# Token mixing written as Strassen's seven block products

### What does this kernel compute?

```python
def _moe_ref(x, w_theta, w_tok_r, w_tok_i, w_ch):
    theta = x @ w_theta
    zr, zi = x * np.cos(theta), x * np.sin(theta)
    yr = np.einsum('ts,bsd->btd', w_tok_r, zr)
    yi = np.einsum('ts,bsd->btd', w_tok_i, zi)
    u = x + yr + yi
    return u + np.maximum(u @ w_ch, 0.0)
def reference(...):
    x = attention(q, k, v)             # 2 x 768 x 512
    x = _moe_ref(x, ...)
    h = gelu(x @ w_in)                 # 1024 columns: u, v
    v_s = einsum('ts,bsd->btd', w_sg, layernorm(v) * g_ln) + b_sg
    return x + (u * v_s) @ w_out
```

### Which lines change?

The mix of both batches becomes one product of 2 x 2 blocks: the weights' blocks are halves of the tokens, the right operand's are a half of the source tokens by a batch, and real and imaginary parts lie one after the other along the sum (6 tiles of 128). Seven products of 6 tiles and 4 banks are made in the order 1, 2, 6, 5, 7, 3, 4; in PSUM some are added to the banks of an earlier one, and each is added to x (four parts, by half and batch). VectorE makes the differences of z (`t1` to `t4`), GpSimd and an accumulating load the sums of weight blocks (`s1`, `s2`, `s3_s4`). ScalarE writes a weight block twice, rounded (high) and as its negative (low), and a DMA issued by GpSimd adds the raw block onto the negative; 21 such jobs replace the 12 splits of token weights. Five more staging buffers lie where w_theta was. The second batch now goes first in the later phases. ScalarE's order at the end of the attention stage changes too: the first jobs and the splits of tiles 2 to 4 stand between the steps of the last chunk. VectorE's order there is as before.

```diff
--- before.py
+++ after.py
...
+        def buffer(n):
+            return stage[:, n, :] if n < STAGE else spare[:, n - STAGE, :]
...
+        PRODUCTS = (
+            (1, 0, 0, True, A11, 2, (0, 0)),
+            (2, 1, 4, True, A12, 2, (0, 0)),
+            (6, 2, 0, False, S2S1, 1, (0, 1)),
+            (5, 3, 4, True, S2S1, 1, (1, 1)),
+            (7, 0, 0, False, S3S4, 1, (1, 1)),
+            (3, 1, 4, False, S3S4, 1, (0, 1)),
+            (4, 2, 0, False, A22, 2, (1, 0)),
+        )
...
+        def z(k, second, b):
+            part = (zr, zi)[k // (CHUNKS // 2)]
+            return part[:, b * CHUNKS + second * (CHUNKS // 2) + k % (CHUNKS // 2), :]
...
+        def right(product, k):
+            r = len(ring_tiles) + k
+            return {1: (z(k, 0, 0), z_made(k, 0, 0)),
+                    2: (z(k, 1, 0), z_made(k, 1, 0)),
+                    6: (ring_raw[:, r % RING, 1, 0:D], (t2_ready, k + 1)),
+                    5: (z(k, 0, 0), (t1_ready, k + 1)),
+                    7: (z(k, 0, 1), (t3_ready, k + 1)),
+                    3: (z(k, 1, 1), z_made(k, 1, 1)),
+                    4: (z(k, 1, 0), (t4_ready, k + 1))}[product]
...
-                    if p.name in ("mix", "sg"):
-                        w_hi, w_lo = ((wtok[:, k, 0, :], wtok[:, k, 1, :]) if p.name == "mix"
-                                      else (wsg_hi[:, k, :], wsg_lo[:, k, :]))
...
+                        mm = pe.matmul(banks[p.bank0 + n][:, 0:cols], still[a], move[w],
+                                       start=(k == 0 and j == 0 and (p.name != "mix" or p.fresh)),
+                                       stop=(k == p.k - 1 and j == 2), skip_group_check=(p.name == "mix"))
...
                 def wait_tile(k):
                     pe.wait_ge(split_lo, p.tile0 + k + 1)
-                    if p.b == 0:
+                    if p.name == "mix":
+                        pe.wait_ge(*filled(p.job0 + k // p.per_job))
...
+            def operand(job):
+
+                raw = buffer(JOB_BUF[job]).rearrange("p (a t) -> p a t", a=2)
+                if job < S2S1 or job >= A22:
+                    act.wait_ge(*loads[load_of_job[job]][3])
+                elif job < S3S4:
+                    act.wait_ge(s2_ready, job - S2S1 + 1)
+                else:
+                    act.wait_ge(s4_ready, job - S3S4 + 1)
+                if job == A12:
                     act.wait_ge(y_done, NCH)
-                if n == YDEAD:
+                if job == S2S1:
                     act.wait_ge(zr_ready, NCH)
                     act.wait_ge(zi_ready, NCH)
+                if job == S3S4:
+                    act.wait_ge(bank_full, phases[1].full0 + DT)
+                if job == A22:
+                    act.wait_ge(bank_full, phases[2].full0 + DT)
+                act.activation(aop_places(job, 0), raw, ACT.Copy)
+                act.activation(aop_places(job, 1), raw, ACT.Copy, scale=-1.0).then_inc(aop_hi_ready, 1)
...
             for i in range(NCH + 2):
                 if 1 <= i <= NCH:
@@ -612,24 +737,32 @@
                     cosine(i - 3)
                 if i >= 2:
                     to_whole(i - 2)
-                if 3 <= i < 3 + PRE:
-                    split_weight(i - 3)
+                if 3 <= i < 3 + CHUNKS // 2:
+                    operand(A11 + i - 3)
                 if i == NCH - 2:
                     for r in range(EARLY):
                         split(r)
-            for n in range(PRE, YDEAD):
-                split_weight(n)
+                if i == NCH:
+                    operand(A12)
+                    split(EARLY)
+                    operand(A12 + 1)
+                    split(EARLY + 1)
+            operand(A12 + 2)
+            split(EARLY + 2)
             sine(NCH - 1)
             cosine(NCH - 1)
 
-
-
-            r, n_split = EARLY, YDEAD
-            mix_over = phases[B].tile0 + AHEAD
+            then = {8: (S2S1, S2S1 + 1), 10: (S2S1 + 2, S2S1 + 3), 11: (S2S1 + 4,), 12: (S2S1 + 5,),
+                    18: (S3S4,), 19: (S3S4 + 1,), 20: (S3S4 + 2,), 21: (S3S4 + 3,), 22: (S3S4 + 4,), 23: (S3S4 + 5,),
+                    26: (A22,), 28: (A22 + 1,), 30: (A22 + 2,)}
+            r, n_split = EARLY + 3, first["ch"]
+            mix_over = phases[MIXES].tile0 + AHEAD
             for p, until in zip(phases, split_until):
                 while r < until:
                     split(r)
-                    if n_split < first["in_v"] or r >= mix_over and n_split < first["sg"]:
+                    for job in then.get(r, ()):
+                        operand(job)
...
+            def t1(k):
+
+                dve.wait_ge(*z_made(k, 0, 1))
+                dve.wait_ge(split_lo, k + 1)
+                dve.tensor_tensor(z(k, 0, 0), z(k, 0, 1), z(k, 0, 0), ALU.subtract).then_inc(t1_ready, 1)
+
+            def t2(k, r):
+
+                dve.wait_ge(*used(r - RING))
+                dve.wait_ge(t1_ready, k + 1)
+                dve.wait_ge(*z_made(k, 1, 1))
+                dve.tensor_tensor(ring_raw[:, r % RING, 1, 0:D], z(k, 1, 1), z(k, 0, 0), ALU.subtract).then_inc(t2_ready, 1)
+
+            def t4(k, r):
+
+                dve.wait_ge(t2_ready, k + 1)
+                dve.wait_ge(split_lo, CHUNKS + k + 1)
+                dve.tensor_tensor(z(k, 1, 0), z(k, 1, 0), ring_raw[:, r % RING, 1, 0:D], ALU.subtract).then_inc(t4_ready, 1)
+
+            def t3(k):
+
+                dve.wait_ge(t1_ready, k + 1)
+                dve.tensor_tensor(z(k, 0, 1), z(k, 1, 1), z(k, 0, 1), ALU.subtract).then_inc(t3_ready, 1)
...
                 while r < until:
+                    product, k = r // CHUNKS, r % CHUNKS
+                    if product == 2:
+                        t2(k, r)
+                        t4(k, r)
+                        dve.wait_ge(t4_ready, k + 1)
                     split(r)
+                    if r in (7, 8):
+                        for n in range(3):
+                            t1(3 * (r - 7) + n)
+                    if product == 3:
+                        t3(k)
...
                     if p.name == "mix":
-                        dve.tensor_tensor(xs, banks[n][:, 0:HALF], xs, ALU.add).then_inc(dve_evac, 1)
+                        if p.earlier:
+                            dve.wait_ge(dve_evac, p.earlier.evac0 + n + 1)
+                        dve.tensor_tensor(xs, banks[p.bank0 + n][:, 0:HALF], xs, ALU.add).then_inc(dve_evac, 1)
...
+            def operand_low(job):
+
+                raw = buffer(JOB_BUF[job]).rearrange("p (a t) -> p a t", a=2)
+                pool.wait_ge(aop_hi_ready, job + 1)
+                if job >= LOWS:
+                    pool.wait_ge(*filled(job - LOWS))
+                pool.dma_start(aop_places(job, 1), raw, accum_op=ALU.add).then_inc(aop_filled[job % LOWS], 16)
+
+            def s1(k):
+
+                w = buffer(S2S1_BUF[k])
+                pool.wait_ge(*loads[load_of_job[S2S1 + k]][3])
+                pool.dma_start(w[:, HALF:S], tok_rows(k, 1)[:, HALF:S], accum_op=ALU.add).then_inc(s1_summed[k], 16)
+
+            def s2(k):
+
+                w = buffer(S2S1_BUF[k])
+                pool.wait_ge(s1_summed[k], 16)
+                pool.tensor_tensor(w[:, 0:HALF], w[:, HALF:S], w[:, 0:HALF], ALU.subtract).then_inc(s2_ready, 1)
+
+            def s3_s4(k):
+
+                w, v = (buffer(n) for n in S3S4_BUF[k])
+                pool.wait_ge(*loads[load_of_job[S3S4 + k]][3])
+                pool.tensor_tensor(w[:, 0:HALF], w[:, 0:HALF], w[:, HALF:S], ALU.subtract).then_inc(s3_ready, 1)
+                pool.wait_ge(*loads[load_of_right[k]][3])
+                pool.tensor_tensor(v[:, 0:HALF], v[:, 0:HALF], v[:, HALF:S], ALU.subtract).then_inc(s4_begun, 1)
+                pool.wait_ge(s3_ready, k + 1)
+                pool.wait_ge(s4_begun, k + 1)
+                pool.tensor_tensor(w[:, HALF:S], v[:, 0:HALF], w[:, 0:HALF], ALU.add).then_inc(s4_ready, 1)
 
...
+                if 3 <= i < 3 + CHUNKS // 2:
+                    operand_low(A11 + i - 3)
                 if i >= 3:
                     real(i - 3)
-            for n in range(PRE, YDEAD):
+            s1(0)
+            for n in range(CHUNKS // 2):
+                operand_low(A12 + n)
+            s2(0)
+            real(NCH - 1)
+            for k in range(1, CHUNKS):
+                s1(k)
+            for k in range(CHUNKS):
+                operand_low(S2S1 + k)
+                if k + 1 < CHUNKS:
+                    s2(k + 1)
+            s3_s4(0)
+            for k in range(CHUNKS):
+                if k + 1 < CHUNKS:
+                    s3_s4(k + 1)
+                operand_low(S3S4 + k)
+            for n in range(CHUNKS // 2):
+                operand_low(A22 + n)
+            for n in range(first["ch"], first["sg"]):
                 split_weight(n)
-            real(NCH - 1)
-            for n in range(YDEAD, first["sg"]):
-                split_weight(n)
-            norm_factors(0)
...
```

(147 more changed lines are left out.)

44 lines of the change are left out of this document (21 added, 23 removed).

### Where does the old version spend its time?

How to read it: one execution, slowest core, us unless ns; L and a number is a source line. 1 busy time by engine, 2 the same in 40 slices (tenths; PEclk the granted TensorE clock), 3 DMA queues, 4 the chain that set the end, 5 groups by cost and what they waited for, 6 DMA issues and landing times.

```text
span 378.2 us, 6028 instructions
## 1 busy us (share of the span) xinstructions
PE 368.4 (97%) x2490; PEld 344.6 (91%) x2490; DVE 182.3 (48%) x265; ACT 131.4 (35%) x213; POOL 112.2 (30%) x82
## 2 busy tenths in 40 slices
PE   5799999999999999999999999999999999999996
PEld 4677787778999999999999998898899999999996
DVE  3547884665697243211454451552360238267514
ACT  1356765668563201111141422355227111202100
POOL 2644984622898300000033510129015000000000
PEclk9699999999999999999999999999999999999999
DMA  8865464530253200000012220006000000000314
GB/s 289 310 258 170 119 210 121 180 129 0 85 164 117 83 29 0 0 2 0 2 28 85 84 83 2 0 2 166 28 2 0 2 0 0 3 1 2 132 36 166
DMA packets 15292, 29.21 MB, mean 77 GB/s; under 512 B 1824, under 2 KB 4000, under 8 KB 15264
## 3 DMA queue, kind: packets, MB, share of 16 engines
q1 hardware_dynamic: 14688, 28.19, 23.0%
q10 hardware_dynamic: 576, 0.63, 0.5%
HBM read 25.67 MB, written 3.15 MB: 76 GB/s over the span
## 4 chain that ended last, share of the span: by engine, by line
PE 91%; issue 3%; POOL 2%; DMA 2%; ACT 1%; DVE 0%; ACTq 0%; POOLq 0%
PE bank L445 55%; PE ypair L445 19%; PE bank L420 8%; PE ypair L394 3%; PE bank L353 2%; DMA k_in<-in_k 2%; PE bank L368 1%; PE bank L407 1%; PE ypair L384 1%; POOL ks L823 1%; POOL qs L811 1%; POOL zr L830 0%; ACT ring L583 0%; DVE am L684 0%; ACT whole L556 0%
## 5 line engine op out<-in xcount | busy, mean ns | idle before, releaser
L445 PE MATMUL bank<-wtok,ring 128*128 128x384 f32 x432 | 78.6, 334 | 0.0
L445 PEld LDWEIGHTS bank<-wtok,ring 128*128 128x128 f32 x432 | 75.3, 188 | 0.1
L445 PE MATMUL bank<-wsg_hi,ring 128*128 128x384 f32 x144 | 38.3, 334 | 0.0
L836 POOL TENSOR_TENSOR win_lo<-stage,win_hi 128x512 fp32r<-128x512 f32 x8 | 13.2, 1660 | 74.6 <-ACT win_hi L599 74.6
L702 DVE TENSOR_TENSOR ring<-x,ring 128x768 fp32r<-128x768 f32 x16 | 17.8, 1117 | 31.9 <-ACT ring L583 31.9
L583 ACT ACTIVATE ring<-x 128x768 fp32r<-128x768 f32 x16 | 13.5, 846 | 46.3 <-PE bank L445 46.3
L445 PE MATMUL ypair<-wtok,ring 128*128 128x384 f32 x144 | 28.5, 334 | 0.0
L836 POOL TENSOR_TENSOR wtok<-stage,wtok 128x768 fp32r<-128x768 f32 x12 | 25.6, 2166 | 7.6 <-ACT wtok L599 7.6
L702 DVE TENSOR_TENSOR ring<-zi,ring 128x512 fp32r<-128x512 f32 x12 | 16.0, 1354 | 23.0 <-ACT ring L583 23.0
L445 PEld LDWEIGHTS bank<-wsg_hi,ring 128*128 128x128 f32 x144 | 26.1, 188 | 0.0
L445 PEld LDWEIGHTS ypair<-wtok,ring 128*128 128x128 f32 x144 | 25.3, 188 | 0.0
(11 more groups left out here) (109 smaller groups left out, 743.5 us busy)
## 6 DMA issues: line engine op xcount, KB each, us to landing
q_in<-in_qT SPq DMA_DIRECT2D x12, 256.0 KB, 4.4
kT_in<-in_kT SPq DMA_DIRECT2D x12, 256.0 KB, 4.4
v_in<-in_v SPq DMA_DIRECT2D x12, 256.0 KB, 3.3
outT<-x SPq DMA_DIRECT2D x16, 192.0 KB, 1.9
k_in<-in_k SPq DMA_DIRECT2D x11, 256.0 KB, 4.4
stage<-in_w_tok_rT SPq DMA_DIRECT2D x6, 384.0 KB, 5.6
stage<-in_w_tok_iT SPq DMA_DIRECT2D x6, 384.0 KB, 3.0
stage<-in_w_sgT SPq DMA_DIRECT2D x6, 384.0 KB, 3.1
```

Of the source, the lines that this page charges most:

```text
L445: mm = pe.matmul(banks[n][:, 0:cols], still[a], move[w], start=(k == 0 and j == 0), stop=(k == p.k - 1 and j == 2))
L836: pool.tensor_tensor(lo, stage[:, (n + DT) % STAGE, 0:src.shape[1]], hi, ALU.subtract).then_inc(w_ready, 1)
```

### How fast was the old version?

| | before |
| --- | --- |
| time, median of 2 (lowest to highest) | 376.88 us (376.66 to 377.1) |
| profiled execution: time, span | 379.98 us, 378.2 us |
| granted TensorE clock, mean | 0.991 |
| TensorE matmul busy | 368.4 us (97%) |
| VectorE busy | 182.3 us (48%) |
| ScalarE busy | 131.4 us (35%) |
| GpSimd busy | 112.2 us (30%) |
| chain that ended last | TensorE 91% |

### What was expected?

The prediction took the token mix to be bound by TensorE alone. It summed 376.9 - 12.5 (fewer matmuls) + 5 (wait before tile 2) + 6 (third and fifth products) = 375.4 us, and predicted 375.5, between 367 and 386 us.

### Faster or slower?

The edit cost 8.7% of the run time.

The kernel with the change takes 410.09 us (median of 11 runs, 408.84 to 413.38) against 377.05 us in the same comparison: a ratio of 1.087, 95% interval 1.084 to 1.090.

A forecast was written before the change was run, and what follows sets the result against it.

The forecast's parts named there:

- the term for the third and fifth products: In the mix, around the third and fifth products: operand making and slowed VectorE work cost another 4 to 8 us.
- The saved matmuls: In the token mix: 504 matmuls in place of 576 remove 12.5 us, all on the path setting the end.
- The wait before tile 2: Start of the mix: operand jobs and splits before ScalarE's last sine delay tile 2 to about 102 us, costing about 5 us.
- The chain and VectorE: Products three to six: operands pass ScalarE, GpSimd, accumulating DMA while VectorE makes z differences, slowed by GpSimd; 4 to 8 us.
- The job period: Operand jobs in the mix: about 3.7 us each, with 1.6 us on ScalarE plus a GpSimd issue and sum.
- The forecast of the other side: Fifth and sixth products: slow accumulating DMAs free buffers late, some 12 us more, about 387 us; slower by over 2%: 0.24.

### Why was the prediction wrong?

The prediction was 375.5 us in a range of 367 to 386: 12.5 us saved by fewer matmuls, against 5 us of waiting before tile 2, the third of the mix, and 4 to 8 us around the third and fifth products. The time was 410.1 us. Two steps failed: the term for the third and fifth products was much too small, with 16.9 us of waits measured behind tile 2, and two costs were put at nothing, the later start of the mix (9.2 us) and the lower clock behind the waits (most of 11.4 us). By stretches the account closes: 9.2 us before the mix, 4.5 before tile 2, 16.9 of later waits, 11.4 of slower matmuls, 12.5 saved and 0.5 behind the mix make 30.0 us, and the two profiled spans differ by 29.9 (the medians by 33.0).

**The main cause.** Strassen's scheme swaps TensorE work for additions, and here the additions cost more TensorE time than they save. GpSimd's 24 sums of weight blocks (128x384, 1.0 to 1.9 us each) sit in a chain with ScalarE's two passes and with the issues of the accumulating DMAs, and they hold up VectorE, which makes each tile ready for TensorE. With the sums alone cut to one column, everything else kept, the mix fell by 16.6 us, from 120.1 to 103.5, where the scheme saves 12.5, and the kernel's ratio to the one before from 1.087 to 1.039. How much of the 16.6 us is the chain and how much the held VectorE is not shown. The second part is the issue of accumulating DMAs by GpSimd in the attention stage: with three of them replaced by a GpSimd subtraction, the mix started 7.5 us earlier and the ratio fell to 1.062.

**The saved matmuls: right.** There are 504 in place of 576, with a median of still 334 ns in the profile, worth 12.5 us. They are visible only as a smaller part of the mix: 87.4 us of work in 120.1.

**The attention stage was left out of the sum.** The prediction added up the mix alone and took its start, 92.8 us, as given. The mix started at 101.9 us, 9.2 us late. In three chunks VectorE's low part of x, which theta needs, took 4.6 to 4.8 us, because it came up while GpSimd issued a DMA and three GpSimd operations stood ready behind it. With a GpSimd subtraction in the place of the issue the same operation took 1.44 us, as in the kernel before.

**The wait before tile 2: right in size, wrong as a term.** About 5 us were forecast, for the reason that operand jobs stand before the last sine on ScalarE, and 4.52 us came. But with the splits put ahead of those jobs the kernel took 411.6 us: the wait went to tile 5 (4.73 us), whose split now stood behind the jobs, and tile 11 came no earlier, because the jobs ahead of it still waited for GpSimd's sums, one of which waited 3.59 us for its accumulating load. Removing a wait pays in full only if nothing behind it waits for the same slow chain.

**The chain and VectorE: right mechanism, far too small.** 4 to 8 us were forecast for both products; the waits behind tile 2 add up to 16.9 us. The forecast's own terms pointed higher: a job of 3.7 us against a tile of 2.1 us falls behind by 1.6 us a tile, some 10 us over the six tiles of one product before what is made ahead (an estimate from these terms), and a VectorE split stood at 2.27 us beside GpSimd (9.09 us for four). What it could not see in the kernel before, where GpSimd issued no DMA, is the hold: behind a DMA issue VectorE is held for the whole run of ready GpSimd work: 2.5 to 3.5 us in the mix. Where copies by ScalarE took the issues' place, the same operations took 1.3 to 1.5 us, and the mix lasted 111.4 us. The shares of sums and issues are not additive: 103.5 us without the sums, 111.4 with the issues moved to ScalarE, 104.6 with both; moving them lengthened the wait before tile 2 by 2.6 us. The job period was nearly right (3.7 us forecast; 4.14 measured in the third product, about 4.5 in the fifth). With each sum put ahead of an issue it fell to 1.9 to 2.5 us, and the kernel's ratio only to 1.069: VectorE was still held (2.84 us for the split of tile 11), and GpSimd's second sum waited 3.84 us for its accumulating load.

**The clock was left out.** The granted clock was 1.00 all through the mix before. Now it averages 0.89 there, and was 0.50 (1.2 GHz) in the stretch that followed the wait of 6.1 us. TensorE was busy 11.4 us longer than the matmul rate of before gives, nearly as much as the scheme saves; most of this is the clock.

**The forecast of the other side named a lesser cost.** It was a slow landing of the accumulating DMAs. The 21 that make the low parts landed in a median of 5.7 to 5.8 us, and TensorE waited for one only once in the mix, 3.28 us; GpSimd's second sum waited 0.97 us for an accumulating load. With all these DMAs kept and only the sums cut the mix fell by 16.6 us, so landing was not the main loss. It was the next in line: once the order was changed, the same sum waited 3.59 and 3.84 us for its load.

The Trainium skill, page "SBUF — State Buffer", section "Who interferes with whom", says that a VectorE instruction with two SBUF inputs contends with a GpSimd instruction that reads SBUF, and that the ports they share are an exclusive lock. The run with copies issued by ScalarE agrees (0.69 us alone, 1.3 to 1.5 us beside sums). The 4.84 us are more than that section states: three GpSimd instructions passed before VectorE's one.

What stays open: even without sums and without GpSimd's issues the mix lasted 104.6 us, 17 us above 87.4, and the largest part shown is the 7.07 us wait before tile 2 (4.52 us where the issues stayed on GpSimd). Waits of 1.62 and 2.12 us in the third product, where VectorE makes the differences of z, also stayed without the sums. Whether the mix could then fall below the 99.9 us of before with another order on ScalarE was not tried, nor a kernel without VectorE's differences.

### What carries over to other kernels?

Before trading TensorE work for additions, write down for one tile the whole chain that makes its operands, engine by engine, and compare it with the tile's TensorE time, which the trade also shortens: here 2.1 us against a loop of 4.14. An accumulating DMA is not free for its issuer: look at what GpSimd has ready behind the issue, and which VectorE operation with two SBUF inputs falls into it. And do not add up single waits of TensorE as if each could be removed: one that shares its cause with a later one only moves.

### What did the runs show of the hardware?

- A VectorE tensor_tensor that starts during GpSimd's issue of a DMA is held until the GpSimd operations ready behind it are through (it ends 0.5 to 0.6 us after the last of them): 4.84 us behind three, 3.44 behind two, 2.53 behind one, but 0.69 us when the one behind is a single column wide.
- The issue of an accumulating DMA of 384 KB shows as 1.20 us on GpSimd, whose next operation can start 0.77 us after the issue began (132.65 and 133.42 us); the DMA lands after a median of 5.7 us. The issue of a copy of the same size shows as 0.60 us on ScalarE's queue.
- After a wait of TensorE of 6.1 us the next 4.3 us ran at a granted clock of 0.50, 12 matmuls in 4.18 us.
